# Elementwise products of a gated linear-attention kernel change engine, from GpSimd to VectorE

**Trace summary.** One profiled execution on the slowest core, in us unless ns is written; L12 is line 12 of the kernel. 1 busy time (PEld: TensorE's weight loads), 2 busy tenths in 40 slices (PEclk: granted clock), 3 DMA queues, 4 the chain that ended last, 5 costly groups with the idle time before them and its releaser, 6 DMA issues. The chain is left out here.

```text
span 1519.4 us, 33281 instructions
## 1 busy us (share of the span) xinstructions
PE 1334.8 (88%) x13192; PEld 1209.3 (80%) x13192; DVE 912.3 (60%) x1042; ACT 551.4 (36%) x1014; POOL 653.7 (43%) x619
## 2 busy tenths in 40 slices
PE   0878889899798997989889898898999999999999
PEld 0767778788687887878778787787989888888888
DVE  5476866868767587675877758687643232232222
ACT  2241335425254352444425354253434322221221
POOL 5475854656556456563655636465422200000000
PEclk9988888989898998999989899898999999999999
DMA  3602112011120301212012120210121011110100
GB/s 62 216 19 48 22 27 48 17 42 34 33 49 17 69 7 32 49 33 54 17 28 47 34 49 17 50 27 12 28 100 54 14 53 42 42 36 5 41 21 21
DMA packets 159736, 61.46 MB, mean 40 GB/s; under 512 B 128625, under 2 KB 157681, under 8 KB 159601
## 3 DMA queue, kind: packets, MB, share of 16 engines
q1 hardware_dynamic: 156144, 54.68, 14.4%
q10 hardware_dynamic: 3456, 4.72, 0.9%
HBM read 45.23 MB, written 14.16 MB: 39 GB/s over the span
## 5 line engine op out<-in xcount | busy, mean ns | idle before, releaser
L456 POOL TENSOR_TENSOR h_lo<-HR,h_hi 128x256 fp32r<-128x256 f32 x144 | 144.7, 1005 | 331.0 <-ACT h_hi L555 330.0
L802 PEld LDWEIGHTS psum<-QK_T 96*64 96x64 f32 x4608 | 160.0, 148 | 132.7 <-DVE QK_T L669 79.5
L802 PE MATMUL psum<-QK_T 96*64 96x32 f32 x4608 | 176.2, 233 | 100.3 <-DVE QK_T L669 99.0
L1050 PE MATMUL psum<-wg_hi,w_hi 128*128 128x512 f32 x648 | 201.5, 392 | 3.2 <-DVE wg_hi L1015 3.2
L551 ACT ACTIVATE SG<-psum 128x256 f32<-128x256 f32 x144 | 54.7, 380 | 258.1 <-PE psum L855 257.6
L1050 PEld LDWEIGHTS psum<-wg_hi,w_hi 128*128 128x128 f32 x648 | 122.7, 190 | 28.7 <-DVE wg_hi L1015 3.4
L870 PE MATMUL psum<-h_hi,wo_hi 128*128 128x256 f32 x432 | 131.6, 305 | 9.3 <-POOL h_lo L456 9.1
L855 PE MATMUL psum<-x_hi,wv_hi 128*128 128x256 f32 x432 | 139.5, 323 | 0.0
L669 DVE TENSOR_TENSOR QK_T<-QK_T,work 96x1024 f32<-96x1024 f32 x72 | 108.9, 1512 | 46.0 <-PE psum L802 45.8
L855 PE MATMUL psum<-x_hi,wg_hi 128*128 128x256 f32 x432 | 136.0, 315 | 0.1
L1021 DVE TENSOR_TENSOR max<-max,psum 128x512 f32<-128x512 f32 x36 | 24.8, 688 | 177.1 <-ACT max L984 177.1
(11 more groups left out here) (132 smaller groups left out, 3293.7 us busy)
## 6 DMA issues: line engine op xcount, KB each, us to landing
work<-in_a_re SPq DMA_DIRECT2D x24, 192.0 KB, 3.1
work<-in_a_im SPq DMA_DIRECT2D x24, 192.0 KB, 3.6
work<-in_q SPq DMA_DIRECT2D x24, 192.0 KB, 3.2
work<-in_k SPq DMA_DIRECT2D x24, 192.0 KB, 3.9
work<-in_v SPq DMA_DIRECT2D x24, 192.0 KB, 3.7
y_dram<-Y SPq DMA_DIRECT2D x48, 96.0 KB, 2.0
X<-y_dram SPq DMA_DIRECT2D x12, 384.0 KB, 3.5
x_dram<-X SPq DMA_DIRECT2D x12, 384.0 KB, 2.5
```

The source lines that it names most:

```text
L456: tt(h_lo[:, f % 2, :], HR[:, f % 2, :], h_hi[:, f % 2, :].bitcast(f32), ALU.subtract).then_inc(hl_done, 1)
L802: m = mm(pL[cols, l % 2, h * HALF:(h + 1) * HALF].rearrange("p (n x) -> p n x", x=x), KT[:, h, cols], QT[:, h, cols].rearrange("p (n two x ...
L1050: m = mm(pH[:, 3 * (j % 2) + b, :], w, x[:, c, :], start=(n == 0), stop=(n == 3 * KC - 1))
```

**Starting point.**

| what | before |
|---|---|
| time, median of 3 runs | 1521.59 us (1516.61 to 1523.72) |
| the profiled execution's own time | 1521.22 us |
| its span | 1519.4 us |
| TensorE matmul busy | 1334.8 us (88%) |
| VectorE busy | 912.3 us (60%), 1042 instructions |
| ScalarE busy | 551.4 us (36%) |
| GpSimd busy | 653.7 us (43%), 619 instructions |
| busy from 600 to 700 us: TensorE, VectorE, GpSimd | 88.51, 73.40, 54.34 us |
| granted TensorE clock, mean over the span | 0.935 |

**Reference program.**

```python
def _attn_ref(q, k, v, a_re, a_im):           # (4, 8, 768, 48) each
    mag = np.sqrt(a_re * a_re + a_im * a_im)
    scale = np.minimum(mag, 0.999) / (mag + 1e-06)
    a_re_n, a_im_n = (a_re * scale, a_im * scale)
    for t in range(S):
        ar, ai = (a_re_n[:, :, t, :, None], a_im_n[:, :, t, :, None])
        new_re = ar * S_re - ai * S_im
        new_im = ar * S_im + ai * S_re
        kv = np.einsum('bhd,bhe->bhde', k[:, :, t], v[:, :, t])
        S_re, S_im = (new_re + kv, new_im)
        y[:, :, t] = np.einsum('bhd,bhde->bhe', q[:, :, t], S_re)

def _moe_ref(x, w_gate, w_val, w_out, rms_g):   # x: 3072 x 384, d_ff 1536
    xn = x / np.sqrt(np.mean(x * x, axis=-1, keepdims=True) + 1e-06) * rms_g
    g = xn @ w_gate
    return (g * (1.0 / (1.0 + np.exp(-g))) * (xn @ w_val)) @ w_out

def _moe2_ref(x, w1, w2, w3, w_out):            # d_ff 768
    return np.maximum(np.maximum(x @ w1, x @ w2), x @ w3) @ w_out
```

**Change tried.** Every GpSimd `tensor_tensor` and `tensor_scalar` of the polar form, of the Newton iteration and of the split of the hidden rows becomes the same operation on VectorE, in the same slot, with the same semaphores. GpSimd keeps the tree of decay totals and the low parts of the first MLP's weights. In slot 0 VectorE does the moved polar product ahead of its own polar work, in the other slots behind it.

```diff
-            def polar(u, slot):                      # GpSimd
-                if slot == 0:
-                    tt(T1[:], AR[:], AR[:], ALU.mult).then_inc(pol_g, 1)
...
+            def polar_products(u, slot):             # VectorE
+                if slot == 0:
+                    dve.wait_ge(a_in, 64 * u + 64)
+                    tt(T1[:], AR[:], AR[:], ALU.mult).then_inc(pol_g, 1)
+                if slot in (6, 10):
+                    tt(T3[:, t, :], T1[:, t, :], T3[:, t, :], ALU.mult).then_inc(pol_g, 1)
+                    tt(T1[:, t, :], T2[:, t, :], T3[:, t, :], ALU.add).then_inc(pol_g, 1)
+                if slot in (12, 13):
+                    tt(Rw[:, t, :], T2[:, t, :], T3[:, t, :], ALU.mult).then_inc(pol_g, 1)
+                if slot == 15:
+                    tt(T3[:], T3[:], Rw, ALU.mult).then_inc(pol_g, 1)
+                if slot == 16:
+                    tt(T3[:], AI[:], T3[:], ALU.mult).then_inc(pol_g, 1)
+                if slot == 17:
+                    tt(T2[:], T2[:], Rw, ALU.mult).then_inc(pol_g, 1)
+                if slot == 18:
+                    tt(T3[:], AR[:], T3[:], ALU.mult).then_inc(pol_g, 1)
+                if slot == 19:
+                    tt(T3[:], T3[:], AI[:], ALU.add).then_inc(pol_g, 1)
+                if slot == 20:
+                    tt(QK, QL.rearrange("p t x -> p (t x)"), KL.rearrange("p t x -> p (t x)"), ALU.mult).then_inc(pol_g, 1)
+                if slot == 21:
+                    tt(QL[:], QL[:], Rw, ALU.mult).then_inc(pol_g, 1)
+                if slot in (24, 25):
+                    for dst, src in ((QP, QL), (KP, KL)):
+                        tt(dst[:, t, :, D:D2], heads(src)[:, t], heads(T2)[:, t], ALU.mult).then_inc(pol_g, 1)
...
+                if slot == 8:                        # VectorE, normalise
+                    dve.wait_ge(norm, NV * u + 2)
+                    tt(R2, R1, R1, ALU.mult).then_inc(newton, 1)
+                    tt(R2, R2, R0, ALU.mult).then_inc(newton, 1)
+                    ts(R2, R2, -0.5, 1.5, ALU.mult, ALU.add).then_inc(newton, 1)
+                    tt(R1, R1, R2, ALU.mult).then_inc(newton, 1)
...
+                    if step == "split":              # VectorE, mlp
+                        dve.wait_ge(hh_done, NF * u + f + 1)
+                        wait(dve, out_acc, NF * u + max(f - 1, 0))
+                        tt(h_lo[:, f % 2, :], HR[:, f % 2, :], h_hi[:, f % 2, :].bitcast(f32), ALU.subtract).then_inc(hl_done, 1)
...
-                        polar(u + 1, slot)
+                        polar_in_order(u + 1, slot)
+            def polar_in_order(u, slot):
+                if slot == 0:
+                    polar_products(u, slot)
+                polar(u, slot)
+                if slot != 0:
+                    polar_products(u, slot)
```

More of the change, by code:

```diff
@@ L375, in _ @@
             tt = nc.gpsimd.tensor_tensor
-            def polar(u, slot):
-                def done(step):
-                    pool.wait_ge(pol_g, G_ALL * u + step)
-                if slot == 0:
-                    pool.wait_ge(a_in, 64 * u + 64)
-                    wait(pool, pol_v, V_ALL * u)
-                    tt(T1[:], AR[:], AR[:], ALU.mult).then_inc(pol_g, 1)
[L384 to L424, removed]
@@ L438, in attention @@
                     tt(TOT[l + 1].rearrange("p h n -> p (h n)"), tot[:, :, 0], tot[:, :, 1], ALU.mult).then_inc(totals, 1)
[L440 to L456, removed]
             def part(u, attention_=attention, **do):
                 for slot in range(SLOTS):
[L460 to L463, removed]
                     if do["attention"]:
@@ L469, in part @@
                             tt(lo, raw, hi.bitcast(f32), ALU.subtract).then_inc(chunk_lo, 1)
-                    if do["polar"]:
-                        polar(u + 1, slot)
-            Rw = R[:].rearrange("p t h d -> p t (h d)")
-            for slot in range(SLOTS):
-                polar(0, slot)
             periods(part, pool.Fori)
@@ L655, in polar, with done @@
                         tt(dst[:, t, :, 0:D], heads(src)[:, t], heads(T1)[:, t], ALU.mult).then_inc(pol_v, 1)
+            def polar_products(u, slot):
+                def done(step):
+                    dve.wait_ge(pol_g, G_ALL * u + step)
+                if slot == 0:
+                    dve.wait_ge(a_in, 64 * u + 64)
+                    wait(dve, pol_v, V_ALL * u)
+                    tt(T1[:], AR[:], AR[:], ALU.mult).then_inc(pol_g, 1)
+                if slot in (6, 10):
+                    t = (slot - 6) // 4
+                    dve.wait_ge(pol_v, V_ALL * u + V_RECIP + 2 * t + 1)
+                    tt(T3[:, t, :], T1[:, t, :], T3[:, t, :], ALU.mult).then_inc(pol_g, 1)
+                    done((G_NEWTON0, G_NEWTON1)[t])
+                    tt(T1[:, t, :], T2[:, t, :], T3[:, t, :], ALU.add).then_inc(pol_g, 1)
+                if slot in (12, 13):
+                    t = slot - 12
+                    if t == 0:
+                        dve.wait_ge(pol_v, V_ALL * u + V_MEPS)
+                    wait(dve, decays_doubled, TPU * (u - 1) + t + 1)
+                    tt(Rw[:, t, :], T2[:, t, :], T3[:, t, :], ALU.mult).then_inc(pol_g, 1)
+                if slot == 15:
+                    dve.wait_ge(pol_v, V_ALL * u + V_RPROD1)
+                    tt(T3[:], T3[:], Rw, ALU.mult).then_inc(pol_g, 1)
+                if slot == 16:
+                    done(G_RDEN)
+                    tt(T3[:], AI[:], T3[:], ALU.mult).then_inc(pol_g, 1)
+                if slot == 17:
+                    tt(T2[:], T2[:], Rw, ALU.mult).then_inc(pol_g, 1)
+                if slot == 18:
+                    dve.wait_ge(pol_a, A_ALL * u + A_ATAN)
+                    dve.wait_ge(pol_v, V_ALL * u + V_SLOPE)
+                    tt(T3[:], AR[:], T3[:], ALU.mult).then_inc(pol_g, 1)
+                if slot == 19:
+                    done(G_ANGLE)
+                    tt(T3[:], T3[:], AI[:], ALU.add).then_inc(pol_g, 1)
+                if slot == 20:
+                    dve.wait_ge(qk_in, 64 * u + 64)
+                    tt(QK, QL.rearrange("p t x -> p (t x)"), KL.rearrange("p t x -> p (t x)"), ALU.mult).then_inc(pol_g, 1)
+                if slot == 21:
+                    dve.wait_ge(pol_v, V_ALL * u + V_DECAY)
+                    done(G_QK)
+                    tt(QL[:], QL[:], Rw, ALU.mult).then_inc(pol_g, 1)
+                if slot in (24, 25):
+                    dve.wait_ge(pol_a, A_ALL * u + A_SIN)
+                    done(G_QDECAY)
+                    wait(dve, tr_ready, 8 * u - 2)
+                    t = slot - 24
+                    for dst, src in ((QP, QL), (KP, KL)):
+                        tt(dst[:, t, :, D:D2], heads(src)[:, t], heads(T2)[:, t], ALU.mult).then_inc(pol_g, 1)
@@ L701, in normalise @@
                     nc.vector.reciprocal(R1, R1).then_inc(norm, 1)
+                if slot == 8:
+                    dve.wait_ge(norm, NV * u + 2)
+                    tt(R2, R1, R1, ALU.mult).then_inc(newton, 1)
+                    dve.wait_ge(newton, 4 * u + 1)
+                    tt(R2, R2, R0, ALU.mult).then_inc(newton, 1)
+                    dve.wait_ge(newton, 4 * u + 2)
+                    dve.nop(nofuse=True)
+                    ts(R2, R2, -0.5, 1.5, ALU.mult, ALU.add).then_inc(newton, 1)
+                    dve.wait_ge(newton, 4 * u + 3)
+                    tt(R1, R1, R2, ALU.mult).then_inc(newton, 1)
                 if slot == 10:
@@ L711, in mlp @@
                 for step, f in mlp_step("dve", slot):
[L712 to L717, removed]
+                    if step == "combine":
+                        dve.wait_ge(silu_done, NF * u + f + 1)
+                        wait(dve, hh_done, NF * u + max(f - 1, 0))
+                        wait(dve, hl_done, NF * u + max(f - 1, 0))
+                        tt(HR[:, f % 2, :], SG[:, f % 2, :], pG[:, f % 2, UT:2 * UT], ALU.mult).then_inc(h_raw, 1)
+                    if step == "split":
+                        dve.wait_ge(hh_done, NF * u + f + 1)
+                        wait(dve, out_acc, NF * u + max(f - 1, 0))
+                        tt(h_lo[:, f % 2, :], HR[:, f % 2, :], h_hi[:, f % 2, :].bitcast(f32), ALU.subtract).then_inc(hl_done, 1)
             def part(u, attention_=attention, **do):
@@ L743, in _ @@
             for slot in range(SLOTS):
-                polar(0, slot)
+                polar_in_order(0, slot)
             periods(part, dve.Fori)
```

**Outcome.** Faster: a run takes 3.9% less time than it did.

The kernel takes 1460.45 us after the change (1460.01 to 1462.11, 4 runs), against 1521.20 us before: the ratio is 0.9606, with an interval from 0.9582 to 0.963. That is 61 us less; the forecast was 23 us less.

What follows compares the result with a forecast made beforehand. The prediction took in-order VectorE to set the pace of the attention levels, with TensorE waiting for its scaling. It summed 1521.6 - 55 won + 30 lost = 1497, say 1498 us, range 1448 to 1565.

Steps and rivals of the forecast that it cites:

- The direction and its mechanism: Whole kernel: faster, chance 0.56; with GpSimd nearly idle, VectorE's stretched instructions give time back.
- the scalings by RT: VectorE's 24 scalings in the attention levels, averaging 3254 ns, would give back 2.03 us each.
- the clip: VectorE's 12 instructions of L630, taking a minimum, 3686 ns on average, would give back 2.75 us each.
- the moved work: On VectorE: subtractions, products and Newton steps add about 19 us per unit, 230 us in 12 units.
- all held instructions: On VectorE: 82 us given back by RT scalings and L630, smaller stretchings perhaps 50 us more.
- the sum on the path: Whole kernel: 1521.6 - 55 + 30 = 1497, say 1498 us.
- Won: In the level chain, where the 82 us mostly sit: 55 us of them counted as won.
- Lost: First half of a period, VectorE without a gap: about 5 us per unit comes in; 30 us counted lost.
- The way to the other side: Level chain: most of net 100 us and h_hi waits land there, some 65 us lost, 1587 us; slower 0.32.

Runs made afterwards that it cites:

- the 1378 us one: The kernel before, with every GpSimd product that the change moves cut to 4 columns of each row, semaphores and hand-offs kept: 1377.59 us.

**Why the time fell by 61 us, and where the prediction went wrong.**

The main cause: GpSimd's products read SBUF while VectorE's instructions with two SBUF inputs wanted to, and VectorE stood still inside its instructions. With the change in place but GpSimd again multiplying constants in the old slots, for nobody, the time went from 1460 to 1706 us and VectorE's busy time up by 263 us; with memsets in the place of these products, GpSimd as busy as before the change but reading nothing, it was 1477 us.

The direction and its mechanism were forecast. The prediction said that the scalings by RT (3.25 us on average, against 1.22 us alone) and the clip (3.69 against 0.94 us) would give back 82 us of VectorE time; they gave 79 us. It said that VectorE's busy time would go to 1010 us; it went to 998 us. The busy time counts the overlap of one instruction's end with the next one's start only once, so it is less than the sum of the instructions' lengths; that sum went from 957 to 1072 us. In lengths, the moved work was 259 us (its groups in the trace after) where the prediction had 230 us, and all held instructions together gave back 144 us (957 + 259 - 1072) where it had about 132 us. So the amounts on VectorE were about right.

The step that failed is the last one, the sum on the path: 55 us won against 30 us lost. Both terms were too small, and they held only shorter or longer waits. The 61 us are two halves on TensorE: in the profiled executions its idle time fell by 31 us (184.6 to 153.5 us, the span less its busy time) and its busy time, for the same 13192 matmuls, by 30 us (1334.8 to 1304.3 us). The prediction's net of 25 us is near the first half, but by luck, since neither of its terms came out; the second half it put at nothing.

- Won: with GpSimd's products cut to 4 columns and the rest of the kernel before in place, the time fell by 141 us, not 55 us (part of it perhaps from GpSimd's own shorter work): 92 us of TensorE's idle time and 52 us of its busy time between the profiled executions, which lie 145 us apart. A hold can be paid for twice on TensorE: a scaling that was held to 5.34 us made TensorE wait 4.92 us, and the 128x256 matmuls behind that wait started 0.21 us apart, where 4 us later they started 0.12 us apart. Over the kernels, the busy time goes with the granted clock: 1409 us at a mean of 0.888 in the 1706 us kernel where GpSimd multiplies constants again, 1334.8 us at 0.935 before, 1304.3 us at 0.963 after, 1282 us at 0.978 in the 1378 us one. The product of the two is 1248 to 1256 us in all eight kernels profiled. That the clock rose because the waits became shorter is shown in the one stretch and argued for the rest; no run separates the two. Nor is the second half exact: fourteen other executions of the kernel before, at 1516 to 1525 us, were granted 0.937 to 0.948, for which that product gives an estimate of 17 to 32 us.
- Lost: the moved work cost 83 us, not 30 us (61 us of TensorE's idle time and 22 us of its busy time between the profiled executions). Cutting the moved products to 4 columns on VectorE saved 46 us, and that kernel was still 37 us slower than the one with the same cut on GpSimd. The prediction had let only 5 us a unit fall where VectorE has no gap, and half of that be lost. How the 37 us divide between the 400 short instructions and their place in an in-order engine stays open.
- The way to the other side, a full VectorE with head-of-line waits for ScalarE's h_hi, exists but is smaller than the gain: VectorE waited 84 us for h_hi after the change, while its wait for ScalarE's SiLU shrank by 74 us. Where the holds stay, the loss wins: with the seven wide polar products of each unit left on GpSimd and all else moved, the time was 1549 us, 29 us more than before.

So the change is two changes. With the seven wide polar products alone moved, which run beside the scalings by RT and the clip, the kernel took 1439 us, 81 us less than before, though GpSimd still made h_lo at 0.98 us each (1.01 us before); so faster hand-offs of h_lo are not the cause. Moving the rest on top of that cost 21 us. The prediction summed them as one.

**What to carry to other kernels.**

When two instructions of one form differ in length on VectorE, look at what GpSimd reads at that moment: the busy time of VectorE then contains waiting, and the shortest of the group is its price. Move first the GpSimd work that stands beside the critical engine's two-input instructions, and price each part of such a move by itself; here one part gave 81 us and the other took 21 us back. A hold on the way to TensorE can cost more than its own length: here the matmuls behind the gap ran slower too.

**What the runs showed of the hardware.**

VectorE did not get its turn after one GpSimd instruction. The scaling that began at 664.15 us stood through a GpSimd instruction under way and three more that followed it without a gap, until 668.4 us, and another took 9.53 us while GpSimd ran products, weight splits and steps of the tree without a pause from 99.90 to 111.2 us:

```profile
100.59 9.53 DVE L669 TENSOR_TENSOR QK_T<-QK_T,RT 96x1024 f32<-96x1024 f32 x1 [1.42 <-PE psum L802]
```

The Trainium skill, "SBUF — State Buffer", section "SBUF: two separate sides", says that whichever of the two starts first has the shared pair of SBUF ports for its whole instruction and the other fully blocks. The trace agrees that it blocks, but here it blocked for several instructions.

GpSimd is held the other way round too: its subtractions and tree steps stretch beside VectorE, as the subtraction with a median of 0.74 us that took 1.71 us behind the held scaling, and the tree step of 96x32 that took 1.38 us beside a scaling, where the larger one of 96x64 had taken 0.29 us. Instructions of VectorE with PSUM and one SBUF input kept their time: the product into HR took 407 ns with GpSimd reading again and 412 ns in the kernel before, and 407 to 413 ns in the other kernels.
